# Decay attention into two MoE layers: w_b's products in two parts, a's turning between them, and the first tile of pairs in two halves

## The chip, the cores and the metric

The kernel runs on one NeuronCore of a Trainium2 chip. The metric is device time in microseconds for one execution. Engines: TensorE (PE; its weight loads are PEld), VectorE (DVE), ScalarE (ACT), GpSimd (POOL) and SyncE (SP), which issues all DMAs.

## What is computed

```python
def _attn_ref(r, k, v, w, u):          # B, H, S, D = 4, 8, 768, 48
    for t in range(S):
        kt, vt, rt, wt = (k[:, :, t], v[:, :, t], r[:, :, t], w[:, :, t])
        cur = np.einsum('bhd,bhe->bhde', u[None] * kt, vt)
        y[:, :, t] = np.einsum('bhd,bhde->bhe', rt, state + cur)
        state = wt[:, :, :, None] * state + np.einsum('bhd,bhe->bhde', kt, vt)

def _moe_ref(x, phi, w1, w2):          # x 3072x384, phi 384x32, 8 experts, F = 1024
    logits = x @ phi
    d = softmax(logits, over tokens);  slot_input = d.T @ x      # 32 slots, 4 per expert
    slot_out[e] = np.maximum(slot_input[e] @ w1[e], 0.0) @ w2[e]
    return softmax(logits, over slots) @ slot_out

def _moe2_ref(x, w_a, w_b, w_out):     # w_a, w_b 384x1536, w_out 1536x384
    return (x @ w_a) * (x @ w_b) @ w_out
```

The second layer takes x = c @ slot_out, where c has 32 columns, one for each slot. So with a = slot_out @ w_a and b = slot_out @ w_b (32 rows each) a token's output is the sum over pairs of slots i, j of c_i c_j (a_i b_j) @ w_out. The kernel uses that: pair products of c on one side, pair products of a and b times w_out (called g) on the other, and one product of the two.

## The kernel before, in words

**Attention and logits** (to about 130 us) go over 24 units of 128 tokens, four batches by six blocks. The change doesn't touch them.

**Slots' sums.** TensorE sums d.T @ x into bank A0 (L1213). ScalarE copies it in two pieces to si_part (L659, L660). TensorE turns si_part with matmuls on stack_id into C1 (L1219, L1221), VectorE copies that to si_z (L876), and TensorE sums the softmax's denominators in RB (L1223).

**Pairs of c.** For each of the 24 units GpSimd multiplies c's columns with those d further on, d = 0 to 15, 512 elements (L540), and for d = 16 32 elements (L542). Units go in groups of four over four buffers. `pairs_back(n)` (L1197) turns a unit with four transposes (L1201) into one of three banks in turn, after a wait for GpSimd (cc_done) and for the bank; each fourth has a fifth transpose (L1206). ScalarE keeps even units (and the last), VectorE odd ones, in SBUF (L668, L868, L872, L696).

**Experts.** For each of eight experts: `hidden(e)` (L1229, 24 matmul instructions), ScalarE's Relu (L674), `hidden_back(e)` (two transposes, L1246), VectorE's copy (L889), `slots_out(e)` into A0. The order on TensorE is written by hand: hidden_back(e), hidden(e+1), slots_out(e), then the units of pairs that `cc_units[e]` lists. ScalarE and VectorE have the same list. Before the loop stand pairs_back(0), pairs_back(1), the turning of si_part, pairs_back(2), hidden(0), pairs_back(3). Weights are loaded by SP in one queue; each late load waits for a count of hidden or slots_out: w_a for the fourth slots_out, w_b for the fifth, w_out for the sixth (L457 to L463).

**a and b.** The slots' outputs, scaled (L893) and turned (L1268, L897), meet w_a and then w_b (L1271 to L1277): 24 matmul instructions each, with 384 columns, in four column groups, into C0 and C1. ScalarE copies a (L685), VectorE b (L903) to wab. TensorE turns a into RB and b into KB, three transposes each (L1282), and both wait for both copies. pairs_back(22) stands between, pairs_back(23) behind. ScalarE copies a to aT (L691, L692), VectorE b to bT (L908, L909), tile 0 first and then tiles 1 to 11; a tile has 32 slots and 16 of them again.

**Pairs of a and b.** For each of 12 tiles t VectorE makes a_i b_(i+d) for d = 0 to 16, 544 elements (`multiply_pairs`, L920); GpSimd makes b_i a_(i+d) for d = 1 to 16, 512 elements, into q2, two buffers (L556); VectorE adds them (`add_pairs`, L926); ScalarE copies the last 32 (L700). TensorE then makes four terms with w_out (`g_term`, L1292, eight instructions of 384 columns) into banks 0 to 3, and each fourth tile the tails (`g_tail`) into bank 4. qq has three buffers, which q_used and q_tail_done set free. Ahead of the loop TensorE waits for all of aT and bT and for the last copies from the pairs' banks (L1286 to L1290).

**Output.** g is split in high and low parts, and 24 units of c-pairs are multiplied with it (52 us of TensorE without a gap), scaled and stored.

Names: banks 0 to 7 are C0, C1, RB, KB, A0, A1, YB, MB (cum, sc, xp in the profile are pairs of banks 0-1, 2-3, 4-5). All matmuls through the helper `mm` have line L982.

Of the kernel before, what the change touches and what calls it, by code (L numbers as in the profile page):

```python
# [5 lines left out]
ALU = mybir.AluOpType  # L6
ACT = mybir.ActivationFunctionType
# [4 lines left out]
P = 128  # L12


def decay_attention_into_two_moe_layers(
# [15 lines left out]
    NT = v.shape[0]  # L31
# [29 lines left out]
    with ctx:  # L61
# [3 lines left out]
        def sem(name):  # L65
            return ctx.enter_context(nc.semaphore(name))
# [200 lines left out]
        so_done = sem("so_done")  # L267
        pe_soT = sem("pe_soT")
        soT_done = sem("soT_done")
        pe_ab = sem("pe_ab")  # L270
        ab_done = sem("ab_done")
        pe_abT = sem("pe_abT")
        aT_done = sem("aT_done")
        bT_done = sem("bT_done")
        q1_done = sem("q1_done")
        q2_done = sem("q2_done")
        q_done = sem("q_done")
        q_tail_done = sem("q_tail_done")
        pe_tail = sem("pe_tail")
# [193 lines left out]
        def _(pool):  # L473
# [73 lines left out]


            for t in range(F2 // P):
                if t < 2:  # L550

                    pool.wait_ge(aT_done, t + 1)
                    pool.wait_ge(bT_done, t + 1)
                if t >= 2:
                    pool.wait_ge(q_done, t - 1)
                g.tensor_tensor(q2[:, t % 2].rearrange("p (d i) -> p d i", i=NS), slots_of(bT, t, ND), shifted(aT, t, 1, ND),  # L556
                                ALU.mult).then_inc(q2_done, 1)


        @block.scalar  # L560
        def _(act):
# [100 lines left out]
            def keep_products(n):  # L662

                if n % 2 == 0 or n == NT - 1:
                    q, b = n // B, n % B
                    act.wait_ge(pe_cc, n + 1)
                    dst = ccT_b[:, q] if b == B - 1 else ccT_a[:, q, b]
                    s.activation(dst, back_bank(n)[:, :], ACT.Copy).then_inc(cc_kept[0], 1)  # L668

            def hidden_out(e):  # L670
                act.wait_ge(pe_h, e + 1)
                if e >= 2:
                    act.wait_ge(pe_hT, e - 1)
# [81 lines left out]
        def _(dve):  # L755
# [146 lines left out]
            dve.wait_ge(pe_ab, 2)  # L902
            ve.tensor_copy(wab[:, 1], C1[:, 0:F2G]).then_inc(ab_done, 1)  # L903
            dve.wait_ge(pe_abT, 2)
            src = KB[:, 0:F2G].rearrange("p (t i) -> p t i", i=NS)

            def copy_b(tiles):
                ve.tensor_copy(bT[:, tiles, 0:NS], src[:, tiles])  # L908
                ve.tensor_copy(bT[:, tiles, NS:DBL], src[:, tiles, 0:HALF]).then_inc(bT_done, 1)  # L909

            copy_b(slice(0, 1))
            dve.wait_ge(bT_done, 1)
            dve.wait_ge(aT_done, 1)

            def multiply_pairs(t):
# [4 lines left out]
                ve.tensor_tensor(qq[:, t % QB].rearrange("p (d i) -> p d i", i=NS), slots_of(aT, t, ND + 1), shifted(bT, t, 0, ND + 1),  # L920
                                 ALU.mult).then_inc(q1_done, 1)

            def add_pairs(t):
                dve.wait_ge(q1_done, t + 1)
                dve.wait_ge(q2_done, t + 1)
                ve.tensor_tensor(qq[:, t % QB, NS:], qq[:, t % QB, NS:], q2[:, t % 2], ALU.add).then_inc(q_done, 1)  # L926

            multiply_pairs(0)
            copy_b(slice(1, F2 // P))
            add_pairs(0)  # L930
            dve.wait_ge(bT_done, 2)
            dve.wait_ge(aT_done, 2)
            for t in range(F2 // P):
                if t + 1 < F2 // P:
                    multiply_pairs(t + 1)
                if t + 1 < F2 // P:
                    add_pairs(t + 1)

            def lower_g():
                for t in range(GT):  # L940
# [37 lines left out]
        def _(pe):  # L978
# [218 lines left out]
            def pairs_back(n):  # L1197
                pe.wait_ge(cc_done, n + 1)
                bank_free(n)
                for m in range(GT):  # L1200
                    last = t_.transpose(back_bank(n)[:, m * P:(m + 1) * P], cc[:, n % B, m * P:(m + 1) * P], ident[:, :])  # L1201
                last.then_inc(pe_cc, 1)
                if n % B == B - 1:

                    bank_free(n, 1)
                    t_.transpose(back_bank(n, 1)[:, 0:P], cc_last[:, n // B % 2].rearrange("p b i -> p (b i)"), ident[:, :]).then_inc(pe_ccl, 1)  # L1206
# [64 lines left out]
            for i, wt in enumerate((wa_sb, wb_sb)):  # L1271
                pe.wait_ge(load_ab[i], 16)
                for kt in range(KT):
                    for g in range(4):
                        last = mm((C0, C1)[i][NS * g:NS * (g + 1), 0:F2G], soT[:, kt], wt[:, kt, g * F2G:(g + 1) * F2G],
                                  start=kt == 0, stop=kt == KT - 1)
                last.then_inc(pe_ab, 1)  # L1277
            pairs_back(NT - 2)
            for i, dst in enumerate((RB, KB)):
                pe.wait_ge(ab_done, 2)  # L1280
                for c in range(F2C):
                    last = t_.transpose(dst[:, c * P:(c + 1) * P], wab[:, i, c * P:(c + 1) * P], ident[:, :])  # L1282
                last.then_inc(pe_abT, 1)
# [18 lines left out]

            for t in range(F2 // P):
                pe.wait_ge(load_wo[t // 4], 16)
                pe.wait_ge(q_done, t + 1)
                if t == F2 // P - 1:
                    g_tail(t - 3).then_inc(pe_tail, 1)
                for m in range(GT):
                    last = g_term(t, m)
                    if t == F2 // P - 1:  # L1310
                        last.then_inc(pe_g, 1)
                if t < F2 // P - 1:
                    last.then_inc(q_used, 1)
# [77 lines left out]
```

## Time and profile before

| | us |
|---|---|
| median of 3 runs | 280.32 (278.65 to 281.4) |
| the profiled execution | 282.81 |
| its span, first to last instruction | 281.1 |
| busy: TensorE, VectorE, ScalarE, GpSimd | 257.3, 159.0, 136.2, 128.0 |

The profile is of one execution; its time is 1.7 us more than the span of its instructions. Times within it count from the first instruction. "Idle before" names what released the engine. PEclk is the clock granted to TensorE: 1.00 is 2.4 GHz and 0.50 is 1.2 GHz.

### The profile page before, as it was taken

To read this page: it belongs to the slowest core of one execution; us is meant where nothing else is said; L and a number is where in the kernel's file an instruction comes from. 1 tells how busy PE (TensorE), PEld (TensorE's weight loads), DVE (VectorE), ACT (ScalarE), POOL (GpSimd) and SP (SyncE) were. 2 spreads that over 40 slices of the span, in tenths; PEclk is the share of its full clock that TensorE was granted. 3 is DMA by queue.
4 is the path that set the end of the run, shared out by engine and by line. 5 is a ranking of instruction groups with operands and counts; after the bars stand their busy time and mean duration, and the time that the engine had idled before them with its cause. 6 is when DMAs were issued, how large, how long until landed. Compare 5 with 4: busy or idle time off the path is not lost.

```text
span 281.1 us, 12919 instructions
## 1 busy us (share of the span) xinstructions
PE 257.3 (92%) x5417; PEld 201.1 (72%) x5417; DVE 159.0 (57%) x347; ACT 136.2 (48%) x331; POOL 128.0 (46%) x144
## 2 busy tenths in 40 slices
PE   5849689999999999999899999959999899999995
PEld 4638578888888888877565654435555499999995
DVE  1344546987978879776532413299662684354410
ACT  4536547878878888733421321220000855545541
POOL 4645445876867868621898873085440000000000
PEclk9797959999999999999999999979999999999999
DMA  7963628899999999879649999700000012222222
GB/s 243 369 197 102 211 64 283 318 332 371 353 336 382 367 337 390 312 255 397 247 127 331 381 412 404 259 0 0 0 2 1 0 56 87 84 100 96 84 86 84
DMA packets 28490, 59.44 MB, mean 211 GB/s; under 512 B 2480, under 2 KB 21552, under 8 KB 28464
## 3 DMA queue, kind: packets, MB, share of 16 engines
q1 hardware_dynamic: 28464, 59.11, 59.1%
q8 instruction: 15, 0.25, 0.4%
q14 instruction: 11, 0.09, 0.1%
HBM read 54.38 MB, written 4.72 MB: 210 GB/s over the span
## 4 chain that ended last, share of the span: by engine, by line
PE 77%; POOL 6%; DVE 4%; issue 4%; ACT 4%; DMA 2%; SPq 1%; POOLq 0%; DVEq 0%
PE bank L982 21%; PE cum L982 16%; PE xp L982 15%; PE sc L982 11%; PE bank L1058 5%; POOL kk L497 4%; PE bank L1095 3%; PE bank L1201 2%; ACT e_neg L574 2%; DMA w_in<-in_w_dram 2%; PE xp L1027 1%; PE xp L1201 1%; POOL cc L540 1%; PE sc L1246 1%; POOL q L556 1%
## 5 line engine op out<-in xcount | busy, mean ns | idle before, releaser
L497 POOL TENSOR_TENSOR kk<-rk_in,e_neg 128x512 f32<-128x512 f32 x24 | 28.4, 1184 | 34.2 <-ACT e_neg L574 34.2
L982 PE MATMUL bank<-g_hi,c_hi 128*128 128x384 f32 x96 | 32.1, 335 | 0.8 <-DVE g_lo L942 0.8
L982 PE MATMUL bank<-g_hi,c_lo 128*128 128x384 f32 x96 | 32.1, 334 | 0.0
L982 PE MATMUL bank<-g_lo,c_hi 128*128 128x384 f32 x96 | 32.1, 334 | 0.0
L540 POOL TENSOR_TENSOR cc<-c_row 128x512 f32<-128x512 f32 x24 | 27.6, 1149 | 9.4 <-ACT c_row L657 5.1
L503 POOL TENSOR_TENSOR rkT<-rk_in 128x512 f32<-128x512 f32 x24 | 30.7, 1281 | 2.4 <-DMA rk_in<-in_rk_dram 2.4
L734 ACT ACTIVATE o_sb<-bank,row_scale 128x384 f32<-128x384 f32 x24 | 14.0, 583 | 27.5 <-PE bank L982 27.5
L556 POOL TENSOR_TENSOR q<-bT,aT 128x512 f32<-128x512 f32 x12 | 16.1, 1345 | 22.5 <-DVE bT L909 11.6
L958 DVE TENSOR_TENSOR c_lo<-ccT_a,c_hi 128x512 fp32r<-128x512 f32 x18 | 12.5, 692 | 20.5 <-ACT c_hi L722 20.5
L510 POOL TENSOR_TENSOR z<-v_in,bon 128x384 f32<-128x384 f32 x24 | 20.0, 833 | 7.6 <-issue 4.9
L982 PE MATMUL cum<-wo_sb,qq 128*128 128x384 f32 x48 | 19.2, 525 | 3.4 <-DVE qq L926 3.4
L574 ACT ACTIVATE e_neg<-cum 128x520 f32<-128x520 f32 x24 | 14.5, 603 | 13.3 <-PE cum L982 13.3
L780 DVE TENSOR_TENSOR rr<-rk_in,cum 128x512 f32<-128x512 f32 x24 | 16.3, 678 | 8.1 <-ACT cum L579 8.1
L1058 PE MATMUL bank<-ident,kk 128*128 128x128 f32 x96 | 16.4, 294 | 4.2 <-issue 2.0
L982 PE MATMUL cum<-mask,lnw 64*64 64x65 f32 x768 | 18.1, 233 | 1.6 <-issue 1.0
L982 PEld LDWEIGHTS bank<-g_hi,c_hi 128*128 128x128 f32 x96 | 18.0, 188 | 1.5 <-DVE c_lo L958 1.5
L982 PE MATMUL sc<-rr,kk 64*64 64x64 f32 x768 | 17.8, 227 | 1.2 <-issue 1.2
L798 DVE TENSOR_TENSOR att<-sc,mask 128x512 f32<-128x512 f32 x24 | 16.5, 689 | 2.7 <-PE sc L982 2.6
L982 PEld LDWEIGHTS bank<-g_lo,c_hi 128*128 128x128 f32 x96 | 18.0, 188 | 0.0
L982 PEld LDWEIGHTS bank<-g_hi,c_lo 128*128 128x128 f32 x96 | 18.0, 188 | 0.0
L982 PE MATMUL sc<-wo_sb,qq 128*128 128x384 f32 x48 | 17.6, 489 | 0.0
L597 ACT ACTIVATE kk_tok<-bank 128x512 f32<-128x512 f32 x24 | 14.3, 595 | 6.7 <-PE bank L1058 5.4
(173 smaller groups left out, 602.2 us busy)
## 6 DMA issues: line engine op xcount, KB each, us to landing
rk_in<-in_rk_dram SPq DMA_DIRECT2D x24, 512.0 KB, 4.8
w_early<-in_moe_w_dram SPq DMA_DIRECT2D x12, 512.0 KB, 5.8
w_early<-in_moe_w_dram SPq DMA_DIRECT2D x8, 768.0 KB, 7.3
w_late<-in_moe_w_dram SPq DMA_DIRECT2D x4, 1536.0 KB, 10.4
w_early<-in_moe_w_dram SPq DMA_DIRECT2D x4, 1536.0 KB, 9.9
w_in<-in_w_dram SPq DMA_DIRECT2D x24, 192.0 KB, 4.1
v_in<-in_v_dram SPq DMA_DIRECT2D x24, 192.0 KB, 4.9
out_dram<-o_sb SPq DMA_DIRECT2D x24, 192.0 KB, 1.9
```

Of the source, the lines that this page charges most:

```text
L497: g.tensor_tensor(by_chunk(kk[:, n % 2]), by_chunk(rk_in[:, n % RKB, 1]), dec, ALU.mult).then_inc(kk_done, 1)
L503: g.tensor_tensor(rkT[:, n % 2], rk_in[:, n % RKB, 0], rk_in[:, n % RKB, 1], ALU.mult).then_inc(rk_done, 1)
L510: g.tensor_tensor(z[:, n % 2], v_in[:, n % VB], bon[:, n % 2].unsqueeze(2).to_broadcast([P, H, D]), ALU.mult).then_inc(z_done, 1)
L540: g.tensor_tensor(cc[:, b].rearrange("p (d i) -> p d i", i=NS), window(row, 0, 0, ND), window(row, 0, 1, ND), ALU.mult)
L556: g.tensor_tensor(q2[:, t % 2].rearrange("p (d i) -> p d i", i=NS), slots_of(bT, t, ND), shifted(aT, t, 1, ND), ALU.mult).then_inc(q2_done, 1)
L574: s.activation(e_neg[:, n % 2], cum, ACT.Exp, scale=-1.0).then_inc(e_neg_done, 1)
L597: s.activation(kk_tok.rearrange("p a t -> p (a t)"), YB, ACT.Copy).then_inc(kk_tok_done, 1)
L734: s.activation(o_sb[:, b % B], bank[6 + b % 2][:, 0:DM], ACT.Copy, scale=row_scale[:, bass.ds(n, 1)]).then_inc(o_done, 1)
L780: ve.tensor_tensor(by_chunk(rr[:, n % 2]), by_chunk(rk_in[:, n % RKB, 0]), e_pos[:, :, :, 0:TC], ALU.mult).then_inc(rr_done, 1)
L798: ve.tensor_tensor(att, scores2, mask[:, 0:TC].unsqueeze(1).unsqueeze(1).to_broadcast([P, 2, HP, TC]), ALU.mult).then_inc(mask_done, 1)
L982: return t_.matmul(o, lhsT, rhs, start=start, stop=stop, skip_group_check=True)
L1058: last = t_.transpose(YB[:, a * P:(a + 1) * P], kk[:, b % 2, a], ident[:, :])
```

## The change

1. On TensorE, pairs_back(1) moves behind the turning of si_part, and pairs_back(2) behind hidden(0). ScalarE keeps unit 2 behind hidden_out(0).
2. w_b's product is made in two parts. Part one has 128 columns of each group (tiles 0 to 3), into C1. Then a's three transposes follow, which wait only for a's copy; then part two, 256 columns, into A0. VectorE copies each part by itself. b's first transpose goes to KB, the other two to A0 behind pairs_back(22). ScalarE copies all of aT in two instructions. VectorE copies bT's tiles 0 to 3 ahead of the first multiplication, and tiles 4 to 11 in tile 2.
3. Tile 0 is made in two halves. For d = 0 to 7 VectorE makes both products and the sum by itself; for d = 8 to 16 VectorE and GpSimd share as before, with 288 elements. TensorE's terms 0 and 1 wait for the first sum, terms 2 and 3 for the second.
4. The wait for the pairs' banks moves behind the 12 tiles' terms.

```diff
+        FIRST_D = ND // 2
@@ gpsimd
-                if t < 2:
-                    pool.wait_ge(aT_done, t + 1)
-                    pool.wait_ge(bT_done, t + 1)
+                if t == 0:
+                    pool.wait_ge(aT_done, 1)
+                    pool.wait_ge(bT_done, 1)
+                if t == 4:
+                    pool.wait_ge(bT_done, 2)
...
+                d = FIRST_D if t == 0 else 1
+                g.tensor_tensor(q2[:, t % 2, (d - 1) * NS:].rearrange("p (d i) -> p d i", i=NS), slots_of(bT, t, ND + 1 - d),
+                                shifted(aT, t, d, ND + 1 - d), ALU.mult).then_inc(q2_done, 1)
@@ scalar
-            for n in range(3):
-                keep_products(n)
+            keep_products(0)
             hidden_out(0)
+            keep_products(2)
...
-            for tiles in (slice(0, 1), slice(1, F2 // P)):
-                s.activation(aT[:, tiles, 0:NS], src[:, tiles], ACT.Copy)
-                s.activation(aT[:, tiles, NS:DBL], src[:, tiles, 0:HALF], ACT.Copy).then_inc(aT_done, 1)
+            s.activation(aT[:, :, 0:NS], src, ACT.Copy)
+            s.activation(aT[:, :, NS:DBL], src[:, :, 0:HALF], ACT.Copy).then_inc(aT_done, 1)
@@ vector
+            dve.wait_ge(pe_b, 1)
+            ve.tensor_copy(wab[:, 1, 0:P], C1[:, 0:P]).then_inc(b_kept, 1)
+            dve.wait_ge(pe_b, 2)
+            ve.tensor_copy(wab[:, 1, P:F2G], A0[:, 0:F2G - P]).then_inc(b_kept, 1)
...
+            dve.wait_ge(pe_bT, 1)
+            copy_b(slice(0, 4), KB[:, 0:P])
+            dve.wait_ge(bT_done, 1)
+            dve.wait_ge(aT_done, 1)
+
+            multiply_pairs(0, 0, FIRST_D)
+            link(ve.tensor_tensor(q2[:, 0, 0:(FIRST_D - 1) * NS].rearrange("p (d i) -> p d i", i=NS), slots_of(bT, 0, FIRST_D - 1),
+                                  shifted(aT, 0, 1, FIRST_D - 1), ALU.mult))
+            add_pairs(0, 1, FIRST_D).then_inc(q_begun, 1)
+            multiply_pairs(0, FIRST_D, ND + 1).then_inc(q1_done, 1)
+            dve.wait_ge(q1_done, 1)
+            dve.wait_ge(q2_done, 1)
+            add_pairs(0, FIRST_D, ND + 1).then_inc(q_done, 1)
+            for t in range(1, F2 // P):
+                if t == 4:
+                    dve.wait_ge(bT_done, 2)
+                multiply_pairs(t).then_inc(q1_done, 1)
+                if t == 2:
+                    dve.wait_ge(pe_bT, 2)
+                    copy_b(slice(4, F2 // P), A0[:, F2G - P:2 * (F2G - P)])
                 dve.wait_ge(q1_done, t + 1)
                 dve.wait_ge(q2_done, t + 1)
+                add_pairs(t).then_inc(q_done, 1)
@@ tensor
             pairs_back(0)
-            pairs_back(1)
             pe.wait_ge(si_part_done, 1)
...
-            pairs_back(2)
+            pairs_back(1)
             pe.wait_ge(siz_done, 1)
...
             hidden(0)
+            pairs_back(2)
             pairs_back(3)
...
+            def slots_through(dst, wt, columns):
                 for kt in range(KT):
                     for g in range(4):
+                        last = mm(dst[NS * g:NS * (g + 1)], soT[:, kt], wt[:, kt, g * F2G + columns.start:g * F2G + columns.stop],
                                   start=kt == 0, stop=kt == KT - 1)
+                return last
...
+            slots_through(C0[:, 0:F2G], wa_sb, slice(0, F2G)).then_inc(pe_a, 1)
+            pe.wait_ge(load_ab[1], 16)
+            slots_through(C1[:, 0:P], wb_sb, slice(0, P)).then_inc(pe_b, 1)
+            pe.wait_ge(a_kept, 1)
+            for c in range(F2C):
+                last = t_.transpose(RB[:, c * P:(c + 1) * P], wab[:, 0, c * P:(c + 1) * P], ident[:, :])
+            last.then_inc(pe_aT, 1)
+            slots_through(A0[:, 0:F2G - P], wb_sb, slice(P, F2G)).then_inc(pe_b, 1)
+            pe.wait_ge(b_kept, 1)
+            t_.transpose(KB[:, 0:P], wab[:, 1, 0:P], ident[:, :]).then_inc(pe_bT, 1)
             pairs_back(NT - 2)
+            pe.wait_ge(b_kept, 2)
+            for c in range(1, F2C):
+                last = t_.transpose(A0[:, F2G - P + (c - 1) * P:F2G - P + c * P], wab[:, 1, c * P:(c + 1) * P], ident[:, :])
+            last.then_inc(pe_bT, 1)
             pairs_back(NT - 1)
-            pe.wait_ge(bT_done, 2)
-            pe.wait_ge(aT_done, 2)
-            pe.wait_ge(ccl_kept, NQ)
-            pe.wait_ge(cc_kept[0], NT // 2 + 1)
-            pe.wait_ge(cc_kept[1], NT // 2 - 1)
+            pe.wait_ge(bT_done, 1)
+            pe.wait_ge(aT_done, 1)
...
+                if t == 0:
+                    pe.wait_ge(q_begun, 1)
+                else:
+                    pe.wait_ge(q_done, t + 1)
...
+                    if t == 0 and m == GT * FIRST_D // ND:
+                        pe.wait_ge(q_done, 1)
...
+                        pe.wait_ge(bT_done, 2)
                         g_tail(t - 3)
+            pe.wait_ge(ccl_kept, NQ)
+            pe.wait_ge(cc_kept[0], NT // 2 + 1)
+            pe.wait_ge(cc_kept[1], NT // 2 - 1)
```

## Rows read from the trace of the kernel before

**Rows 1.** The page: TensorE's granted clock in 40 slices; the chain by engine
```profile
PEclk9797959999999999999999999979999999999999
...
PE 77%; POOL 6%; DVE 4%; issue 4%; ACT 4%; DMA 2%; SPq 1%; POOLq 0%; DVEq 0%
```

**Rows 2.** The chain of waits, 182 to 191 us: start us, us, what
```profile
182.51 1.68 POOL q L556
...
184.29 1.60 DVE qq L926
...
186.03 2.90 PE cum L982 x4
...
190.32 1.29 PE cum L982 x4
```

**Rows 3.** The timeline, 136 to 142 us: start, us, engine, line, operation [idle before]
```profile
136.02 0.27 ACT L660 ACTIVATE lg<-xp 128x129 f32<-128x129 f32 x1
...
137.22 0.25 POOL L542 TENSOR_TENSOR cc_last<-c_row 128x32 f32<-128x32 f32 x1
...
137.52 0.66 PE L1201 MATMUL bank<-ident,cc 128*128 128x128 f32 x4 [0.66 <-POOL cc_last L542]
...
138.02 0.75 PE L982 MATMUL cum<-stack_id,lg 128*128 128x32 f32 x6
...
139.46 1.50 PE L982 MATMUL cum<-w_early,si_z 128*32 128x256 f32 x24
...
139.85 0.25 POOL L542 TENSOR_TENSOR cc_last<-c_row 128x32 f32<-128x32 f32 x1
...
141.49 0.41 PE L1246 MATMUL sc<-ident,lg 128*128 128x128 f32 x2
```

**Rows 4.** The timeline, 178 to 182.2 us
```profile
178.39 2.12 PE L982 MATMUL cum<-wb_sb,lg 128*32 128x384 f32 x24
...
178.64 0.49 ACT L685 ACTIVATE cc<-cum 128x384 f32<-128x384 f32 x1 [5.75 <-PE cum L982]
...
180.57 0.56 DVE L903 COPY cc<-cum 128x384 f32<-128x384 f32 x1 [3.81 <-PE cum L982]
...
181.19 0.88 PE L1282 MATMUL sc<-ident,cc 128*128 128x128 f32 x6
...
182.10 0.19 DVE L908 COPY bT<-sc 128x32 f32<-128x32 f32 x1 [0.97 <-PE sc L1282]
```

**Rows 5.** The timeline of VectorE and GpSimd in the pair products
```profile
182.41 0.72 DVE L920 TENSOR_TENSOR qq<-aT,bT 128x544 f32<-128x544 f32 x1
...
185.80 0.71 DVE L920 TENSOR_TENSOR qq<-aT,bT 128x544 f32<-128x544 f32 x1
...
185.96 1.61 POOL L556 TENSOR_TENSOR q<-bT,aT 128x512 f32<-128x512 f32 x1 [0.62 <-DVE qq L926]
...
186.55 1.56 DVE L926 TENSOR_TENSOR qq<-qq,q 128x512 f32<-128x512 f32 x1
...
194.57 0.69 DVE L926 TENSOR_TENSOR qq<-qq,q 128x512 f32<-128x512 f32 x1
```

**Rows 6.** Busy time by stretch: from:to, us, PE, PEld, DVE, ACT, POOL, PEclk, DMA
```profile
31.60:33.60 2.00, 0.05 (x1) 0.00 (x0) 1.65 (x4) 0.07 (x1) 1.47 (x2) 1.00 0.64 133
...
35.40:38.80 3.40, 2.38 (x93) 2.20 (x87) 1.07 (x3) 1.69 (x4) 2.31 (x2) 0.50 0.19 50
...
182.40:186.03 3.63, 0.21 (x3) 0.04 (x1) 3.15 (x5) 1.48 (x6) 2.89 (x3) 0.94 0.00 0
186.03:188.72 2.69, 2.69 (x5) 1.48 (x6) 2.66 (x3) 0.34 (x2) 2.06 (x2) 0.50 0.00 0
```

**Rows 7.** The timeline of ScalarE: the last copy of the pairs' banks
```profile
183.43 0.33 ACT L696 ACTIVATE lgT<-bank 128x128 f32<-128x128 f32 x1
```

**Rows 8.** The load of w_b: its issue, and its landing in the DMA view
```profile
163.69 0.37 SPq L459 DMA_DIRECT2D wb_sb<-in_moe_w_b_dram  x1
...
wb_sb<-in_moe_w_b_dram SPq DMA_DIRECT2D x1, 2304.0 KB, 12.8
```

More of the change, by code:

```diff
@@ L269, in decay_attention_into_two_moe_layers @@
         soT_done = sem("soT_done")
-        pe_ab = sem("pe_ab")
-        ab_done = sem("ab_done")
-        pe_abT = sem("pe_abT")
+        pe_a = sem("pe_a")
+        pe_b = sem("pe_b")
+        a_kept = sem("a_kept")
+        b_kept = sem("b_kept")
+        pe_aT = sem("pe_aT")
+        pe_bT = sem("pe_bT")
         aT_done = sem("aT_done")
@@ L276, in decay_attention_into_two_moe_layers @@
         q2_done = sem("q2_done")
+        q_begun = sem("q_begun")
         q_done = sem("q_done")
@@ L549, in _ @@
             for t in range(F2 // P):
-                if t < 2:
-                    pool.wait_ge(aT_done, t + 1)
-                    pool.wait_ge(bT_done, t + 1)
+                if t == 0:
[3 more added lines that the diff above has]
+                    pool.wait_ge(bT_done, 2)
                 if t >= 2:
                     pool.wait_ge(q_done, t - 1)
-                g.tensor_tensor(q2[:, t % 2].rearrange("p (d i) -> p d i", i=NS), slots_of(bT, t, ND), shifted(aT, t, 1, ND),
-                                ALU.mult).then_inc(q2_done, 1)
+                d = FIRST_D if t == 0 else 1
+                g.tensor_tensor(q2[:, t % 2, (d - 1) * NS:].rearrange("p (d i) -> p d i", i=NS), slots_of(bT, t, ND + 1 - d),
+                                shifted(aT, t, d, ND + 1 - d), ALU.mult).then_inc(q2_done, 1)
         @block.scalar
@@ L683, in _ @@
                     keep_products(n)
-            act.wait_ge(pe_ab, 1)
-            s.activation(wab[:, 0], C0[:, 0:F2G], ACT.Copy).then_inc(ab_done, 1)
-            act.wait_ge(pe_abT, 1)
+            act.wait_ge(pe_a, 1)
+            s.activation(wab[:, 0], C0[:, 0:F2G], ACT.Copy).then_inc(a_kept, 1)
+            act.wait_ge(pe_aT, 1)
             src = RB[:, 0:F2G].rearrange("p (t i) -> p t i", i=NS)
-            for tiles in (slice(0, 1), slice(1, F2 // P)):
-                s.activation(aT[:, tiles, 0:NS], src[:, tiles], ACT.Copy)
-                s.activation(aT[:, tiles, NS:DBL], src[:, tiles, 0:HALF], ACT.Copy).then_inc(aT_done, 1)
+            s.activation(aT[:, :, 0:NS], src, ACT.Copy)
+            s.activation(aT[:, :, NS:DBL], src[:, :, 0:HALF], ACT.Copy).then_inc(aT_done, 1)
             keep_products(NT - 2)
@@ L901, in _, with copy_b, multiply_pairs @@
             ve.tensor_tensor(pairsel, by_pair[:, :, 0, 0], by_pair[:, :, 1, 0], ALU.add).then_inc(rowsel_done, 1)
[L902 to L915, printed above, removed]
+            dve.wait_ge(pe_b, 1)
+            ve.tensor_copy(wab[:, 1, 0:P], C1[:, 0:P]).then_inc(b_kept, 1)
+            dve.wait_ge(pe_b, 2)
+            ve.tensor_copy(wab[:, 1, P:F2G], A0[:, 0:F2G - P]).then_inc(b_kept, 1)
+            def copy_b(tiles, src):
+                src = src.rearrange("p (t i) -> p t i", i=NS)
+                ve.tensor_copy(bT[:, tiles, 0:NS], src)
+                ve.tensor_copy(bT[:, tiles, NS:DBL], src[:, :, 0:HALF]).then_inc(bT_done, 1)
+            def multiply_pairs(t, d0=0, d1=ND + 1):
                 if t >= QB:
@@ L919, in multiply_pairs, with add_pairs @@
                     dve.wait_ge(q_tail_done, t - QB + 1)
-                ve.tensor_tensor(qq[:, t % QB].rearrange("p (d i) -> p d i", i=NS), slots_of(aT, t, ND + 1), shifted(bT, t, 0, ND + 1),
-                                 ALU.mult).then_inc(q1_done, 1)
-            def add_pairs(t):
+                return ve.tensor_tensor(qq[:, t % QB, d0 * NS:d1 * NS].rearrange("p (d i) -> p d i", i=NS),
+                                        slots_of(aT, t, d1 - d0), shifted(bT, t, d0, d1 - d0), ALU.mult)
+            def add_pairs(t, d0=1, d1=ND + 1):
+                return ve.tensor_tensor(qq[:, t % QB, d0 * NS:d1 * NS], qq[:, t % QB, d0 * NS:d1 * NS],
+                                        q2[:, t % 2, (d0 - 1) * NS:(d1 - 1) * NS], ALU.add)
+            dve.wait_ge(pe_bT, 1)
[17 more added lines that the diff above has]
+                    copy_b(slice(4, F2 // P), A0[:, F2G - P:2 * (F2G - P)])
                 dve.wait_ge(q1_done, t + 1)
                 dve.wait_ge(q2_done, t + 1)
[L926 to L937, printed above, removed]
+                add_pairs(t).then_inc(q_done, 1)
             def lower_g():
@@ L1270, in _ @@
             pe.wait_ge(soT_done, 1)
-            for i, wt in enumerate((wa_sb, wb_sb)):
-                pe.wait_ge(load_ab[i], 16)
+            def slots_through(dst, wt, columns):
                 for kt in range(KT):
                     for g in range(4):
-                        last = mm((C0, C1)[i][NS * g:NS * (g + 1), 0:F2G], soT[:, kt], wt[:, kt, g * F2G:(g + 1) * F2G],
+                        last = mm(dst[NS * g:NS * (g + 1)], soT[:, kt], wt[:, kt, g * F2G + columns.start:g * F2G + columns.stop],
                                   start=kt == 0, stop=kt == KT - 1)
-                last.then_inc(pe_ab, 1)
-            pairs_back(NT - 2)
[L1279 to L1283, printed above, removed]
-            pairs_back(NT - 1)
-            pe.wait_ge(bT_done, 2)
-            pe.wait_ge(aT_done, 2)
-            pe.wait_ge(ccl_kept, NQ)
-            pe.wait_ge(cc_kept[0], NT // 2 + 1)
-            pe.wait_ge(cc_kept[1], NT // 2 - 1)
+                return last
+            pe.wait_ge(load_ab[0], 16)
+            slots_through(C0[:, 0:F2G], wa_sb, slice(0, F2G)).then_inc(pe_a, 1)
[8 more added lines that the diff above has]
+            t_.transpose(KB[:, 0:P], wab[:, 1, 0:P], ident[:, :]).then_inc(pe_bT, 1)
+            pairs_back(NT - 2)
+            pe.wait_ge(b_kept, 2)
+            for c in range(1, F2C):
+                last = t_.transpose(A0[:, F2G - P + (c - 1) * P:F2G - P + c * P], wab[:, 1, c * P:(c + 1) * P], ident[:, :])
+            last.then_inc(pe_bT, 1)
+            pairs_back(NT - 1)
+            pe.wait_ge(bT_done, 1)
+            pe.wait_ge(aT_done, 1)
             def g_term(t, m):
@@ L1304, in _ @@
                 pe.wait_ge(load_wo[t // 4], 16)
-                pe.wait_ge(q_done, t + 1)
+                if t == 0:
+                    pe.wait_ge(q_begun, 1)
+                else:
+                    pe.wait_ge(q_done, t + 1)
                 if t == F2 // P - 1:
```

## The prediction

> **What bounds the kernel now.** I read the page first. TensorE carries 77% of the chain that ended last, and its granted clock is below full in a few slices only [rows 1]. So a saving counts where TensorE waits, or runs at half clock. The chain of waits shows two such places inside the change.
>
> The first is the turning of the slots' inputs. Their last part leaves ScalarE at 136.29 us (136.02 + 0.27), but the matmuls that turn them start at 138.02, because the transposes of pair unit 1 stand ahead of them and wait for GpSimd's unit 1, ready at 137.47. The first expert's products start at 139.46 [rows 3].
>
> The second is the start of the pair products. From the end of w_b's products to the first term on w_out the chain goes VectorE copy, six transposes, copies to aT and bT, first multiplication, GpSimd's 1.68 us multiplication, VectorE's 1.59 us addition, term [rows 2, 4]. TensorE does 0.21 us of work in 3.63 us, its clock falls near the end of that stretch, and the next 2.69 us run at 0.50 [rows 6]. Tile 1 starts at 190.32: tile 0 took 4.29 us (190.32 - 186.03), where at full clock it takes 4 terms x 0.645 = 2.58, since two terms take 1.29 [rows 2]. So half clock and the start cost 1.71 us. Later tiles are bound by TensorE: VectorE and GpSimd make one in about 2.23 us (188.11 - 185.88, ends of two additions) against 2.58 [rows 2, 5].
>
> **Part 1, slots' inputs turned at once.** Now the turning starts behind unit 0's transposes, near 136.65, and takes 0.75, to 137.4; VectorE's copy to si_z follows while unit 1's transposes run from 137.52 (their data is no earlier). They hold TensorE 0.5 (137.52 to 138.02), and hidden(0) starts near 138.1 instead of 139.46: 1.36 us earlier. It doesn't all stay. hidden(0) holds TensorE some 1.43 of its 1.50, to 139.53; unit 2's transposes go to 139.97; unit 3's need GpSimd's 140.10 (139.85 + 0.25), which this edit doesn't move, so they run 140.15 to 140.6, the tail transpose to 140.7, and hidden_back(0) starts near 140.72 where it was 141.49, or 141.46 by its weight load [rows 3]. I take **0.74 us**. Ends: 0, if the pairs set the pace again later, and 1.36, if they don't at all. ScalarE keeps unit 2 behind hidden_out(0) now; the bank is wanted only two units later. Of the loads that hang on TensorE's progress, w_b is the tight one: issued at 163.69, landed 12.8 later at 176.5, wanted at 178.39 [rows 4, 8]. It is issued earlier by the same 0.74, so the margin of 1.9 stays. If the queue did not follow, 1.9 less 0.74 would still be there.
>
> **Part 2, w_b in two parts.** Same number of matmuls twice: 24 of 384 columns become 24 of 128 and 24 of 256. Busy time is 2.12 for 384 and 1.50 for 256, so 0.62 for each 128 and 0.88 for 128 [rows 3, 4]. On this trace's own clock: part one 178.39 to 179.27. ScalarE has a by 179.13 (178.64 + 0.49), under that part; a's three transposes issue from 179.2, and part two starts near 179.65 and ends at 181.15, against 180.51 before. So 0.64 is lost to the split and a's turning. Behind it VectorE copied 384 elements in 0.56 and 32 in 0.19, so 1.05 ns for one and 0.42 for 256: 181.61. b's first transpose has by then been made under part two's tail from the copy of part one. The two copies into bT, now four tiles (128 and 64 elements), overlap a little and take some 0.4: the first multiplication starts at **182.00** instead of 182.41 [rows 5], 0.41 earlier. Ends: 0.1 later, if the extra waits cost 0.1 each, and 0.8 earlier, if VectorE's copy of part two is overlapped fully. b's other eight tiles are copied at t = 2, while the addition there waits for GpSimd: no cost; without that cover 0.7.
>
> **Part 3, tile 0 in two halves.** VectorE and GpSimd exclude each other here. The multiplication from 182.41 ends at 183.13 and GpSimd's ends at 184.19, 1.06 later; the pair 185.80/185.96 does the same (186.51, 187.57); and the addition from 186.55 ends at 188.11, 0.54 behind GpSimd, taking 1.56 where alone it takes 0.69 [rows 2, 5]. So an instruction of 512 elements takes 1.06 on GpSimd and 0.54 on VectorE once the other has let go, and in proportion 0.60 for 288 on GpSimd, 0.24 and 0.30 for 224 and 288 on VectorE. A VectorE instruction of 256 alone is 0.43 (0.69 less half of 0.54).
>
> The order from 182.00: VectorE's first half to 182.43; GpSimd's upper part, waiting, to 183.03; VectorE's lower multiplication to 183.27; it must be seen before the addition goes, and GpSimd's tile 1 is ready, so that takes 1.06, to 184.33; lower addition to 184.57. The first term starts 0.14 later (186.03 against 185.89): 184.71. Upper multiplication and addition: done near 185.37, in time for terms 2 and 3. Then tile 1: multiplication 185.30 to 186.01, GpSimd's tile 2 until 187.07, addition until 187.61, so tile 1's terms can start at **187.75**. Tile 0 at full clock ends at 184.71 + 2.58 = 187.29, so tile 1 waits 0.46. It starts 2.57 us before the old 190.32, part 2's 0.41 included. After it TensorE is the bound again.
>
> The other order is that VectorE keeps the way for its two back-to-back multiplications. Then the lower addition ends near 183.5, upper near 185.16, tile 1's near 187.4, and it starts at 187.5: 2.8 gained. The trace has no two such instructions back to back with GpSimd waiting, so both ends stay. I take the first, nearest to the three rows where the waiting engine went next. The Trainium skill, "SBUF — State Buffer", section "Who interferes with whom", says that issue order decides who blocks, which gives the first order too; a queue inside VectorE that skips GpSimd would give the second, and tile 1 0.25 us sooner.
>
> **Part 4, the late wait.** The last copy from the pairs' banks ended at 183.76 [rows 7], and ScalarE is earlier in the new order. The first term at 184.7 would not have waited for it: 0, and up to 0.3 under the second order.
>
> **The clock.** TensorE's idle time ahead of the first term shrinks from 3.6 us to about 2.2 (182.45 to 184.71). In the early part of this kernel, 2.0 idle us (31.60 to 33.60) were followed, with work between, by 0.50 from 35.40 on [rows 6]. So I expect one half-clock stretch again. Its price was 1.71; of it 0.46 falls into the wait ahead of tile 1, and a part before the first term. Between 1.25 (all in work) and 0.75 (0.5 of it in idle time) I take 1.0.
>
> **Sum.** 0.74 + 2.57 - 1.0 = 2.3 us. The profiled execution took 282.81 (span 281.1, 1.7 around it), so 280.5 there. That execution lies 2.5 above the median of 280.32; carried over, **278.0 us**.
>
> **Rivals.**
> Clock kept: the idle time is too short to lose it, or is filled by the first half. For it: idle time falls by 1.4 us, and the end of the old stretch only just saw the fall (0.94 mean over 3.63 [rows 6]). Against: the fall at 35.4 us. Gain 0.74 + 2.57 = 3.3, time 277.0; with the second order of part 3, 276.7. The Trainium skill, "TensorE: Matmul & The Clock Gate", section "Why this matters for your kernels", would by its advice on idle gaps let one of 2.0 us pass. The row at 31.60 speaks against that, so I leave this case behind the forecast.
>
> The early turning is given back: the expert stage comes to wait for GpSimd's pairs, one every 1.31 us, as unit 3 shows. Against: an expert with three units takes TensorE some 4.3 (1.50, as much for its output, three times 0.44), and three units take GpSimd 3.9. Gain 1.6, time 278.7.
>
> The halves gain nothing: an additional GpSimd multiplication gets in ahead of the upper addition, so tile 1 is 1.06 later. For it: GpSimd took its turn each time in rows 5. Gain 1.2, time 279.1.
>
> Slower: the clock. The halves let TensorE start, stop before the upper half and stop again before tile 1, so that its clock stays at half through tiles 1 and 2 and beyond, where no idle time hides it. From 35.40 it stayed at 0.50 for 3.4 us with 2.38 of work [rows 6]. Each further 3.4 us at half clock costs 1.7; with two of them 2.3 - 3.4 = -1.1, time 281.4. It decides from the second one on (1.4 of further stretches takes the gain away). Against: from tile 1 TensorE has no idle time, and a busy 2.69 us brought the clock back before.
>
> **How the numbers follow.** Chances: forecast 0.43, clock kept 0.32, turning given back 0.08, halves nothing 0.12, slower 0.05. The forecast's own spread is 0.8 us either way, and that of the three runs shown is 1% (278.65 to 281.4). Range 276.2 to 279.8: it takes in the clock kept with the second order and the halves without gain. About 1%, or 2.8 us (277.5), is what a measurement of this kernel can tell from no change: faster by more has nearly all of "clock kept" and a quarter of the forecast, 0.42; within 1% 0.54; slower 0.04.
>
> **What would show it.** hidden(0) 1.36 before, relative to the slots' sums, but hidden_back(0) only 0.74, with unit 3's transposes waiting for GpSimd. First pair multiplication 0.4 earlier relative to so's copy. GpSimd's 288 element product near 1.03 us, VectorE's lower product near 0.9, lower addition near 1.3. First term 2.7 us behind the first multiplication, and tile 1's 5.75 behind (7.91 before). A clock row at 0.50 once in that stretch. Wrong: tile 1's first term less than 1.5 us earlier, or a wait within tiles 2 to 11.

## The result, and the profile after

The changed kernel takes 279.51 us (median of 20 runs, 277.12 to 281.02) where the kernel before takes 282.05 (20 runs, 278.53 to 284.14). The ratio is 0.994, with an interval of 0.9913 to 0.9967: 0.6% faster, or 1.7 us. The ratio leaves out runs more than 1.5% above the fastest of their kernel, while the medians keep them; so the medians lie further apart, 2.5 us. In a later comparison (e9 below) the same kernel had 0.9886 (0.9829 to 0.9943); the two intervals overlap. The profiled execution took 279.31, with a span of 277.6.

That is 3.5 us less than the profiled execution of before, but not all of it is the change's. ScalarE's copy of the slots' sums, ahead of which nothing was changed, starts at 134.08 where it started at 135.74. So the two traces are laid side by side from that copy on ("from the copy" below). From there to the end of the span it was 145.36 us (281.1 - 135.74) and is 143.52: the change brought 1.84 us in this execution. Ahead of the copy the granted clock of the two executions differs as well: the page of the changed kernel shows a 9 in all slices before the one at the pair products, where [rows 1] has three lower ones.

```profile
PEclk9999999999999999999999999979999999999999
```

These slices alone don't give the 1.66 us between the two copies, as an execution with two lower slices (e8 below) has its copy at 134.10.

The timeline of the changed kernel at the slots' sums, which answers to [rows 3]:

```profile
134.36 0.28 ACT L668 ACTIVATE lg<-xp 128x129 f32<-128x129 f32 x1
...
135.03 0.75 PE L996 MATMUL cum<-stack_id,lg 128*128 128x32 f32 x6
...
135.89 0.66 PE L1215 MATMUL bank<-ident,cc 128*128 128x128 f32 x4
...
136.47 1.50 PE L996 MATMUL cum<-w_early,si_z 128*32 128x256 f32 x24
...
138.16 0.25 POOL L548 TENSOR_TENSOR cc_last<-c_row 128x32 f32<-128x32 f32 x1
...
138.47 0.66 PE L1215 MATMUL xp<-ident,cc 128*128 128x128 f32 x4
...
139.07 0.38 PE L1259 MATMUL sc<-ident,lg 128*128 128x128 f32 x2
```

The turning (135.03) no longer stands behind unit 1's transposes (135.89). hidden(0) starts 2.39 from the copy, where it was 3.72. Unit 3's transposes at 138.47 wait for GpSimd's 138.41 (138.16 + 0.25), and hidden_back(0) starts at 139.07, 4.99 from the copy instead of 5.75. So 1.33 was won and 0.57 given back, 0.76 is left.

The timeline at a and b, and at the first tile's pairs, which answers to [rows 4, 5]:

```profile
175.95 0.84 PE L996 MATMUL cum<-wb_sb,lg 128*32 128x128 f32 x24
...
176.74 0.55 PE L1300 MATMUL sc<-ident,cc 128*128 128x128 f32 x3
...
177.22 1.50 PE L996 MATMUL xp<-wb_sb,lg 128*32 128x256 f32 x24
...
178.79 0.42 DVE L910 COPY cc<-xp 128x256 f32<-128x256 f32 x1 [1.64 <-PE xp L996]
...
179.58 0.43 DVE L922 TENSOR_TENSOR qq<-aT,bT 128x256 f32<-128x256 f32 x1
179.69 2.23 POOL L564 TENSOR_TENSOR q<-bT,aT 128x288 f32<-128x288 f32 x2 [11.20 <-DVE bT L915]
...
179.92 0.95 DVE L935 TENSOR_TENSOR q<-bT,aT 128x224 f32<-128x224 f32 x1
...
180.90 1.26 DVE L926 TENSOR_TENSOR qq<-qq,q 128x224 f32<-128x224 f32 x1
...
182.57 0.46 DVE L926 TENSOR_TENSOR qq<-qq,q 128x288 f32<-128x288 f32 x1
182.94 0.72 DVE L922 TENSOR_TENSOR qq<-aT,bT 128x544 f32<-128x544 f32 x1
...
183.10 1.60 POOL L564 TENSOR_TENSOR q<-bT,aT 128x512 f32<-128x512 f32 x1 [1.19 <-DVE qq L926]
...
183.70 1.56 DVE L926 TENSOR_TENSOR qq<-qq,q 128x512 f32<-128x512 f32 x1
```

The first multiplication starts 45.50 from the copy (46.67 before). VectorE's second product of 224 elements takes 0.95 and the lower addition 1.26, though VectorE takes 0.39 for that many alone (e6 below): both stood behind GpSimd, first its tile 0 and then its tile 1.

The chain from the lower addition on, which answers to [rows 2], and the stretches, which answer to [rows 6] (columns as there):

```profile
180.90 1.27 DVE qq L926
...
182.31 2.00 PE cum L996 x4
184.31 2.51 PE sc L996 x4
186.82 1.29 PE cum L996 x4
```

```profile
180.20:182.31 2.11, 0.06 (x1) 0.03 (x1) 2.08 (x3) 0.75 (x2) 1.72 (x2) 1.00 0.00 0
182.31:184.30 1.99, 1.99 (x5) 1.18 (x6) 1.92 (x4) 0.23 (x1) 1.20 (x1) 0.73 0.00 0
184.30:186.80 2.50, 2.50 (x6) 1.30 (x5) 2.50 (x5) 0.23 (x1) 1.87 (x2) 0.53 0.00 0
186.80:192.00 5.20, 5.20 (x18) 3.08 (x17) 5.11 (x5) 0.46 (x2) 3.30 (x3) 1.00 0.00 0
```

The first term starts 2.73 behind the first multiplication (3.62 before) after 2.1 us without work, at full clock. The clock falls 0.9 us later, while TensorE is busy (a mean of 0.73 over 1.99 us is 0.92 at full clock and 1.07 at half), and stays at half nearly to the end of tile 0, which takes 4.51. Tile 1 starts 52.74 from the copy, where it was 54.58: the 1.84 again. From there to the end both kernels take 90.78.

### The profile page after: what moved, and what is told of

It reads as the page before. It is cut to its first block, busy times and chain, and to the rows that moved or that the text cites. A ratio compares the mean times of both kernels' runs of the same rounds, so it can differ in the third digit from the quotient of the medians.

```text
span 277.6 us, 12971 instructions
## 1 busy us (share of the span) xinstructions
PE 254.6 (92%) x5441; PEld 198.9 (72%) x5441; DVE 159.6 (58%) x351; ACT 135.9 (49%) x329; POOL 128.0 (46%) x144
## 4 chain that ended last, share of the span: by engine, by line
PE 79%; POOL 5%; DVE 5%; issue 5%; ACT 4%; DMA 2%; SPq 0%; POOLq 0%
PE bank L996 22%; PE cum L996 16%; PE xp L996 15%; PE sc L996 12%; PE bank L1072 5%; POOL kk L503 4%; PE bank L1109 3%; PE bank L1215 2%; ACT e_neg L582 2%; DMA w_in<-in_w_dram 2%; PE xp L1041 1%; PE xp L1215 1%; PE sc L1259 1%; DVE g_lo L956 1%; DVE c_lo L972 0%
## 5 line engine op out<-in xcount | busy, mean ns | idle before, releaser
L564 POOL TENSOR_TENSOR q<-bT,aT 128x512 f32<-128x512 f32 (+1 forms) x12 | 16.3, 1362 | 21.2 <-DVE bT L915 11.2
L996 PE MATMUL cum<-wo_sb,qq 128*128 128x384 f32 x48 | 18.3, 505 | 2.1 <-DVE qq L926 2.1
L996 PE MATMUL sc<-wo_sb,qq 128*128 128x384 f32 x48 | 18.7, 515 | 0.0
L996 PEld LDWEIGHTS sc<-rr,kk 64*64 64x64 f32 x768 | 14.6, 138 | 3.8 <-issue 3.8
```

The lines of the kernel that those rows point to most:

```text
L564: g.tensor_tensor(q2[:, t % 2, (d - 1) * NS:].rearrange("p (d i) -> p d i", i=NS), slots_of(bT, t, ND + 1 - d), shifted(aT, t, d, ND + 1 - ...
L996: return t_.matmul(o, lhsT, rhs, start=start, stop=stop, skip_group_check=True)
```

## The experiments

All times are in us from the copy of the slots' sums, from one profiled execution each; ratios are to the kernel before on the same chip. e1 to e4 ran on one chip, e5 to e8 on a second, e9 to e12 on a third. "Clock" tells whether half clock was granted at tiles 0 and 1.

| kernel | hidden_ back(0) | first multiplication | first term | tile 1 | end | clock | ratio (interval) |
|---|---|---|---|---|---|---|---|
| before | 5.75 | 46.67 | 50.29 | 54.58 | 145.36 | half | |
| before again (e10) | 5.74 | 46.65 | 50.26 | 54.77 | 145.55 | half | none, one execution |
| changed | 4.99 | 45.50 | 48.23 | 52.74 | 143.52 | half | 0.994 (0.9913 to 0.9967) |
| changed again (e9) | 5.01 | 45.51 | 48.24 | 52.75 | 143.49 | half | 0.9886 (0.9829 to 0.9943) |
| e1 turning only | 4.99 | 45.88 | 49.50 | 53.80 | 144.55 | half | 0.9962 (0.9915 to 1.0009) |
| e2 no halves | 5.02 | 45.51 | 49.13 | 53.64 | 144.39 | half | 0.9977 (0.9936 to 1.0017) |
| e3 before, kept warm | 5.74 | 46.66 | 50.29 | 53.11 | 143.84 | full | 0.9952 (0.9912 to 0.9992) |
| e4 changed, kept warm | 5.00 | 45.49 | 48.23 | 51.33 | 142.34 | full | 0.990 (0.9863 to 0.9938) |
| e5 GpSimd waits | 5.03 | 45.53 | 47.38 | 51.36 | 142.39 | full | 0.9864 (0.9774 to 0.9954) |
| e6 VectorE alone | 5.03 | 45.52 | 46.82 | 50.01 | 141.05 | full | 0.9834 (0.9739 to 0.9929) |
| e7 e6, kept warm | 5.03 | 45.52 | 46.82 | 50.01 | 141.03 | full | 0.986 (0.9783 to 0.9937) |
| e8 wait early | 5.03 | 45.53 | 48.26 | 51.35 | 142.30 | full | 0.9898 (0.9818 to 0.9977) |
| e11 before, VectorE alone | 5.73 | 46.65 | 49.52 | 54.02 | 144.76 | half | 0.9943 (0.9897 to 0.9989) |
| e12 e6, tile 0 whole | 4.99 | 45.49 | 47.69 | 50.50 | 141.24 | full | 0.9833 (0.9782 to 0.9883) |

The ratios' intervals are 0.3 to 1% to each side, so differences between these kernels are read from the stage's times; two executions of one kernel agree there within 0.2 us where both lost the clock, and e4 with e8 and e6 with e7 within 0.04 where they kept it.

**e1, the turning alone.** The kernel before with this:

```diff
             pairs_back(0)
-            pairs_back(1)
             pe.wait_ge(si_part_done, 1)
...
-            pairs_back(2)
+            pairs_back(1)
...
             hidden(0)
+            pairs_back(2)
             pairs_back(3)
```

(and ScalarE's keep_products(2) behind hidden_out(0)).

> The kernel before with only the slots' inputs turned at once. Theory (the sum of the prediction): hidden(0) starts about 1.33 us nearer to the copy of the slots' sums (3.72 us before), but unit 3's transposes wait for GpSimd, so hidden_back(0) and all behind it gain 0.74 to 0.79; ratio 0.997. Rival: the pairs take it back before the pair products start, so the first pair multiplication is 46.67 us behind the copy of the slots' sums as before; ratio 1.000.

hidden_back(0) comes 0.76 earlier, the first multiplication 0.79, the end 0.81. The theory holds in the stage's times; the pairs take nothing back later. The ratio's interval reaches 1.

**e2, no halves.** The changed kernel with tile 0 whole; GpSimd makes its 512 elements of it and TensorE waits for one sum:

```diff
-            multiply_pairs(0, 0, FIRST_D)
...
-            add_pairs(0, FIRST_D, ND + 1).then_inc(q_done, 1)
-            for t in range(1, F2 // P):
+            for t in range(F2 // P):
```

> The changed kernel with tile 0 made whole again, as in the kernel before. Theory: first term 3.45 to 3.6 us behind the first multiplication instead of 2.7, tile 1's terms bound by TensorE, and the half-clock stretch lands on tiles 0 and 1 in full; the stage ends 0.6 to 0.9 us later than in the changed kernel, so the halves are worth 0.2 to 0.3%. Rival (halves gain nothing, since the additions of tiles 0 and 1 hang on the same turns of VectorE and GpSimd): within 0.2 us of the changed kernel.

The first term is 3.62 behind the first multiplication and the end 0.87 later than in the changed kernel: the halves are worth 0.9 us where both lose the clock. Against e1 it has only the split of w_b: first multiplication and first term 0.37 earlier, but the end only 0.16 (no more than two executions can differ by), as tile 0 takes 4.51 instead of 4.30. That this belongs to the split isn't shown: the kernel before took 4.29 for tile 0 in one execution and 4.51 in the other (e10). With full clock the halves would be worth about 0.6: tile 1 could start at 3.62 + 2.82 = 6.44 behind the first multiplication with tile 0 whole, and starts at 5.84 with the halves (e4). This is an estimate, not run.

**e3 and e4, the clock.** Matmuls of ones into C0, which is free there and which the first term overwrites (15 in e3, 9 in e4):

```diff
             pairs_back(NT - 1)
+            for _i in range(9):
+                mm(C0[:, 0:P], ones[:, :], ones[:, :])
```

> The kernel before with 15 matmuls of ones into bank C0 (free by then) behind the last transposes of the pairs; their results are overwritten. Theory (the clock costs 1.71 us here): granted clock 1.00 all through, tile 0 takes 2.6 to 2.8 us instead of 4.29, ratio 0.994. Rival (the late start of tile 1 is the additions' fault, not the clock's): tile 1 starts no earlier than q_done(2) lets it, 2.1 us behind tile 0's first term, and the ratio is above 0.998.

> The changed kernel with 9 such matmuls. Theory: the clock stays at 1.00 and tile 1's first term comes at the end of its addition, about 5.8 us behind the first pair multiplication instead of 7.24: 1.4 us less than the changed kernel, ratio to before 0.989. Rival (the clock's loss is mostly hidden in the wait ahead of tile 1, as the prediction's term of 1.0 has it): 1.0 us less or under.

The chain of e3, and then that of e4:

```profile
182.42 3.35 PE cum L982 x30
...
185.85 1.53 PE cum L982 x4
187.38 1.29 PE sc L982 x4
188.67 1.29 PE cum L982 x4
```

```profile
183.48 1.57 DVE qq L926
...
185.19 1.53 PE cum L996 x4
186.72 1.29 PE sc L996 x4
```

The clock over tile 0 of e3 (columns as in [rows 6]):

```profile
185.85:188.67 2.82, 2.82 (x9) 1.76 (x10) 2.75 (x4) 0.35 (x2) 2.19 (x2) 1.00 0.00 0
```

In e3 tile 0 takes 2.82 and tile 1 starts 1.47 earlier than before: the half clock cost 1.5 us there. In e4 tile 1 starts 1.41 earlier than in the changed kernel, and now the chain goes through tile 1's addition (183.48) as the prediction had it. The rival, 1.0 or less, falls at tile 1. Of the 1.41 the end keeps 1.18: the first four instructions behind a wait take 1.53 where four in a row take 1.29, and in e4 that is at tile 1. That the matmuls of ones kept the clock in e4 is not shown, as the changed kernel can keep it without them (e8); for e3 the evidence is better, as the kernel before lost it in both of its executions.

**e5, GpSimd waits for the first half.**

```diff
+                if t == 1:
+                    pool.wait_ge(q_begun, 1)
```

> The changed kernel with one more wait: GpSimd's multiplication for tile 1 waits for tile 0's first half to be added (q_begun). Theory (VectorE and GpSimd exclude each other, and the lower addition of tile 0 lost 0.85 us to GpSimd's tile 1): the lower addition takes 0.4 instead of 1.27, the first term comes 0.85 earlier, 1.9 us behind the first multiplication; tile 1's addition ends where it did, 5.68 behind it. If the clock is kept by the shorter idle time, the end comes 1.2 earlier, otherwise 0 to 0.4. Rival (the addition is slow for its own sake): lower addition over 1 us, first term not earlier.

```profile
180.45 0.93 POOL L566 TENSOR_TENSOR q<-bT,aT 128x288 f32<-128x288 f32 x1 [11.19 <-DVE bT L917]
...
180.68 0.94 DVE L937 TENSOR_TENSOR q<-bT,aT 128x224 f32<-128x224 f32 x1
...
181.66 0.39 DVE L928 TENSOR_TENSOR qq<-qq,q 128x224 f32<-128x224 f32 x1
...
182.13 1.34 POOL L566 TENSOR_TENSOR q<-bT,aT 128x512 f32<-128x512 f32 x1 [0.75 <-DVE qq L928]
...
182.19 1.53 PE L998 MATMUL cum<-wo_sb,qq 128*128 128x384 f32 x4 [1.18 <-DVE qq L928]
182.45 1.33 DVE L928 TENSOR_TENSOR qq<-qq,q 128x288 f32<-128x288 f32 x1
```

The lower addition takes 0.39 and the first term is 1.85 behind the first multiplication. The upper addition now stands behind GpSimd (182.45, 1.33), so tile 1 is where it is in e4. All of this is as expected. Idle time ahead of the first term is 1.18, and this execution kept its clock.

**e6 and e7, VectorE alone.** The multiplications of GpSimd in this stage go, and VectorE makes them (e7 has three matmuls of ones as well):

```diff
-                g.tensor_tensor(q2[:, t % 2, ...], slots_of(bT, ...), shifted(aT, ...), ALU.mult).then_inc(q2_done, 1)
...
                 multiply_pairs(t).then_inc(q1_done, 1)
-                dve.wait_ge(q1_done, t + 1)
-                dve.wait_ge(q2_done, t + 1)
+                link(second_product(t))
                 add_pairs(t).then_inc(q_done, 1)
```

> The changed kernel with both products of all 12 tiles on VectorE; GpSimd makes none. Theory of exclusion: a tile of 544 + 512 + 512 elements takes VectorE 1.9 to 2.0 us alone, less than the 2.23 that the two engines took together; first term 1.3 us and end of tile 1's addition 4.3 us behind the first multiplication (2.73 and 5.68 in the changed kernel), and TensorE's 2.58 for a tile still bounds the rest: 1.3 to 2.6 us less than the changed kernel, the more the better the clock is kept. Rival (they share, GpSimd's work was additional speed): a tile takes over 2.6 us and TensorE waits in each tile, slower than the changed kernel.

> e6 with 3 matmuls of ones into C0 behind the last transposes of the pairs, as in e4. If e6 keeps its clock by itself: within 0.1 us of e6. If e6 loses it: 1.0 to 1.4 us less. In both cases the stage ends 1.4 us ahead of e4 (tile 1's addition at 4.3 against 5.68), ratio to before 0.985.

```profile
179.07 0.43 DVE L911 TENSOR_TENSOR qq<-aT,bT 128x256 f32<-128x256 f32 x1
...
179.41 0.38 DVE L928 TENSOR_TENSOR q<-bT,aT 128x224 f32<-128x224 f32 x1
...
179.83 0.39 DVE L915 TENSOR_TENSOR qq<-qq,q 128x224 f32<-128x224 f32 x1
...
180.37 1.53 PE L991 MATMUL cum<-wo_sb,qq 128*128 128x384 f32 x4 [0.62 <-DVE qq L915]
...
181.37 0.72 DVE L911 TENSOR_TENSOR qq<-aT,bT 128x544 f32<-128x544 f32 x1
...
182.01 0.68 DVE L919 TENSOR_TENSOR q<-bT,aT 128x512 f32<-128x512 f32 x1
182.72 0.69 DVE L915 TENSOR_TENSOR qq<-qq,q 128x512 f32<-128x512 f32 x1
183.34 0.72 DVE L911 TENSOR_TENSOR qq<-aT,bT 128x544 f32<-128x544 f32 x1
...
183.56 1.53 PE L991 MATMUL cum<-wo_sb,qq 128*128 128x384 f32 x4 [0.38 <-DVE qq L915]
```

A tile takes VectorE 1.97 alone (181.37 to 183.34), where the two engines together took 2.23. Tile 1 starts 4.49 behind the first multiplication, and the end is 2.47 earlier than in the changed kernel, 1.29 earlier than in e4, which kept its clock as e6 did. e7 is the same within 0.02: e6 kept its clock by itself.

**e8, the wait for the banks put back.** Three lines moved ahead of g_term again.

> The changed kernel with the wait for the pairs' banks put back ahead of the first term. Theory: the last copy is done over 1 us before the first half's addition, so nothing moves (under 0.05 us in the stage). Rival: the first term moves later by the time to that copy.

The first term moves by 0.03, so the late wait is worth nothing, as both said. What I had not expected is the end, 1.2 us earlier than in the changed kernel. Its chain and stretches:

```profile
183.74 1.57 DVE qq L926
...
185.45 1.53 PE cum L996 x4
186.98 1.29 PE sc L996 x4
```

```profile
180.30:182.36 2.06, 0.01 (x1) 0.03 (x1) 2.03 (x3) 0.70 (x2) 1.66 (x2) 1.00 0.00 0
182.36:185.40 3.04, 2.82 (x8) 1.41 (x8) 2.97 (x5) 0.29 (x2) 1.62 (x2) 1.00 0.00 0
185.40:192.00 6.60, 6.55 (x21) 3.93 (x22) 6.53 (x9) 0.63 (x3) 4.76 (x3) 1.00 0.01 2
```

TensorE was idle for the same 2.1 us, and the clock stayed at 1.00. The wait was passed with nothing to wait for, so this is in effect the changed kernel in another execution. The chip may matter, though: e5 to e8 ran on one chip, and all four kept the clock.

**e9 and e10, the two kernels again.** No edit.

> The changed kernel once more. Theory (its idle time of 2.1 us ahead of the first term loses the clock in some executions only): the stage from the copy of the slots' sums to the end takes either 143.5 us, with half clock after the first term, or 142.3 without; the median lies between the two cases, ratio to before 0.989 to 0.994. Rival (the clock always falls, and the early wait of e8 kept it): 143.5.

> The kernel before once more. Theory: with 3.6 us of idle time the clock falls here in each execution, 145.3 to 145.4 us from the copy of the slots' sums to the end, tile 0 in 4.2 to 4.3 us. Rival (it varies as well): 143.8 as in e3.

The stretches of e9, idle time and then tile 0:

```profile
182.90:185.05 2.15, 0.10 (x2) 0.03 (x1) 2.12 (x3) 0.77 (x2) 1.75 (x2) 1.00 0.00 0
185.05:189.56 4.51, 4.51 (x9) 2.50 (x10) 4.44 (x8) 0.46 (x2) 3.09 (x2) 0.62 0.00 0
```

The changed kernel lost its clock again (tile 0 in 4.51, end 143.49), the kernel before too (145.55; its tile 0 took 4.51, where 4.2 to 4.3 was expected). The execution of e9 took 282.02 in all, but its copy of the slots' sums stood at 136.81, so what it took longer lies ahead of this stage. With e8 the changed kernel lost the clock in two of three executions. How often in the long run, and whether the chip decides, was not tried. All five executions with 2.7 us or more of idle time ahead of the first term lost it (before, e10, e1, e2, e11). e5, e6 and e12, one execution each, kept it with 1.2, 0.6 and 1.5 us; of these only e12 ran on a chip on which others lost it.

**e11, VectorE alone in the kernel before.** As e6, in the kernel before, with nothing else changed.

> The kernel before with both products of all tiles on VectorE and nothing else changed. Theory of exclusion: tile 0's addition ends 2.75 us behind the first multiplication (3.47), tile 1's 4.7 to 4.8 (5.70), idle time ahead of the first term 2.9 instead of 3.6; with one half-clock stretch the end comes 0.7 to 1.0 earlier, without 2.4. Rival (the two engines share and GpSimd adds speed): not earlier than before.

Tile 0's addition ends 2.72 behind the first multiplication and tile 1's 4.81, in place of 3.47 and 5.70; the end is 0.60 earlier than before, with half clock, a little less than the 0.7 to 1.0 expected; against e10, the kernel before on the same chip, it is 0.79.

**e12, e6 with tile 0 whole.**

> e6 with tile 0 whole. Theory: the first term comes 2.1 us behind the first multiplication (1.30 in e6), tile 1's 4.7 to 4.9 (4.49), so the halves are worth 0.2 to 0.4 us where the clock is kept, and up to 1.4 more where the idle time of 2 us loses it.

First term 2.20 behind, tile 1 5.01 behind, end 0.19 later than e6. With VectorE alone and the clock kept, the halves are worth 0.2 us, the low end of what was expected; tile 1 was expected at 4.7 to 4.9.

## Why the prediction was right or wrong

**Right: the early turning.** 0.74 was forecast, with hidden(0) 1.36 earlier and 0.62 given back to GpSimd's unit 3. Measured 1.33 and 0.76, and 0.81 at the end of e1.

**Right: the order and the times of the first tile.** Forecast from the first multiplication: first term 2.7, tile 1's addition done 5.6, first multiplication 0.41 earlier. Measured 2.73, 5.68 and 0.38 (1.17 less 0.79). VectorE and GpSimd took turns in the order of rows 5, also for VectorE's two back-to-back multiplications: GpSimd, waiting, went in between (179.92, 0.95). That was open ahead of the run, and the rule of issue order in the Trainium skill, "SBUF — State Buffer", section "Who interferes with whom", is what the trace shows. The second order of the prediction is out.

**Right: the late wait** is worth 0: the first term moved by 0.03 without it (e8).

**Wrong: the size of the clock term, "Between 1.25 (all in work) and 0.75 ... I take 1.0".** It was 1.41 at tile 1 (e4 against the changed kernel). I had put part of the half-clock stretch into the idle time; in the trace all of it lies in tile 0's work, as the clock fell 0.9 us behind the first term. And I had 0.46 of it hidden in the wait ahead of tile 1, which is 0.27: tile 0 at full clock takes 2.82 and not 2.58, since the first four instructions behind a wait take 1.53. So 2.3 became 1.84 in the profiled execution: 0.79 for the turning, 2.46 for the start of tile 1 at full clock (forecast 2.57), less 1.41. Of the measured ratio, 0.6% or 1.7 us, the forecast's 0.8% is inside the interval (0.9 to 2.4 us) but at its end.

**Wrong: how small a change can be told, "About 1%, or 2.8 us".** The chances followed from it: 0.54 for within 1%, against 0.42 for faster by more. With 20 runs of each kernel the interval is 0.3% to each side, and 0.9913 to 0.9967 doesn't contain 1. The change was smaller than 1% and still clear of the noise.

**Wrong: the clock as one case or the other.** Forecast and "clock kept" stood as rivals. The runs show both in one kernel: 143.5 and 142.3 us at the end, so gains of 1.8 and 3.1. "Clock kept" was priced at 3.3 and measured 3.06; the rest is again the 1.53 behind the wait. A median over many executions should lie between, which no run isolates. The two comparisons, 0.994 and 0.9886, are 1.7 and 3.2 us, with intervals that overlap. How much of their difference is noise, how much the clock here and how much the stage ahead of the change is open.

**Wrong: the level.** "Carried over" to 280.32, the median of three runs, the forecast was 278.0; the 20 runs put the kernel before at 282.05 and the changed one at 279.51. The level was 1.5 to 1.7 too low. That the 2.5 between these medians is so near the 2.3 is luck, as the ratio gives 1.7 and the aligned traces 1.84.

**The rivals.** The turning given back: out (e1). The halves nothing: out (e2, 0.9 us). Slower through half clock kept on: half clock ended with tile 0, out. Not among them was that VectorE alone is faster than with GpSimd's help: the rows for it stood in the prediction (1.06 and 0.54 for 512 elements, one after the other), and I didn't add them up.

## What to carry to other kernels

Where two engines exclude each other, add up their turns before splitting work between them: here VectorE alone makes a tile in 1.97 us and both together in 2.23, and e6 is faster than the kernel before (277.09 us median of 6, ratio 0.9834, interval 0.9739 to 0.9929). Against the changed kernel the ratios' intervals overlap (e8: 0.9818 to 0.9977), and the gain is read from the stage: 1.25 us against e8 on the same chip, both at full clock.

An idle gap of TensorE is priced twice, by its length and by the half clock that may follow: 1.2 to 1.5 us at the end here. With some matmuls on constants into a free bank the clock was kept (e3), and with gaps of 1.5 us or less it was kept too (e5, e6, e12), in one execution each. The changed kernel kept it once with its full gap of 2.1 us (e8), so a single execution doesn't show that the shorter gap did it.

To compare small changes, align the traces at the last point that the change doesn't touch: here 1.66 of 3.5 us were ahead of it.

## What the hardware showed that I had not expected

In the changed kernel the clock fell 0.9 us after work had begun again, not in the 2.1 us of idle time before it. In a second execution (e9) it fell in tile 0 as well (0.62 over its 4.51 us), and in a third with the same idle time (e8) not at all. Before resuming, the granted clock was 1.00 in each. The advice on idle gaps of the Trainium skill, "TensorE: Matmul & The Clock Gate", section "Why this matters for your kernels", would let a gap of that length pass; two of three executions disagree.

Four instructions of 384 columns take 1.29 us in a row and 1.53 when they are the first behind a wait, at full clock (e3, e4, e6).
